# Expert up products over packed keys, per batch, in place of a seven-product scheme over features

## What was changed

The attention output of a token is its 256 weights over packed keys (8 heads by 32) times the packed values of its batch. The kernel after does not form it for the experts: for each batch it multiplies the packed values by the up weights of a group (`wp`, 256 by 512), and the up product is that matrix by the attention weights. The seven-product scheme goes, with its operands and copies, and so do the turning of the attention weights on TensorE and the product that attended. Scores come out with keys on partitions and are turned by VectorE in blocks of 32. Groups 1 to 7 run as tiles of 384 tokens; the down product goes block by block, each with its four slices. A tile is two units of 192 tokens; where they are of different batches, the up matmuls have 192 columns. The packed operand of a weight product holds a pair of heads of two batches, so four products serve two batches. The weight products are done in the tiles ahead of their use. The last four groups multiply as before.

```diff
+def pieces(tile):
+    (b0, u0), (b1, u1) = divmod(2 * tile, UNITS), divmod(2 * tile + 1, UNITS)
+    if b0 == b1:
+        return [(b0, u0 * UT, 2 * UT, 0)]
+    return [(b0, u0 * UT, UT, 0), (b1, u1 * UT, UT, UT)]
...
+        def weight_products(group, tile):
+            if tile < 2:
+                return [(2 * i, group, 1, 2 * tile + i) for i in range(2)]
+            if tile >= TILES - 2 and not (isinstance(group, int) and group + 1 == MOE_GROUPS):
+                return [(2 * i, group + 1, 0, 2 * (tile - TILES + 2) + i) for i in range(2)]
+            return []
...
             def scores2(b, u):
...
-                for k in range(2):
-                    for pair in range(PAIRS):
-                        c = 2 * u + k
-                        mm = nc.tensor.matmul(
-                            bank[0:SC, S2_BANK[min(b, 1)][u], k * 256 + pair * 64:k * 256 + (pair + 1) * 64],
-                            qT[min(b, 1)][:, pair, c * SC:(c + 1) * SC], pp_t[b % 2][:, pair, :],
-                            start=True, stop=True)
+                for pair in range(PAIRS):
+                    mm = nc.tensor.matmul(
+                        bank[rows_of(b, pair), S2_BANK[min(b, 1)][u], (pair // 2) * UT:(pair // 2 + 1) * UT],
+                        pp_t[b % 2][:, pair, :], qT[min(b, 1)][:, pair, u * UT:(u + 1) * UT], start=True, stop=True)
...
-            def turn_a2(b, u):
...
-            def attend(b, u):
...
+            def weight_product(s, pair, to):
+                g, hh = pair // 2, pair % 2
+                p_hi, p_lo = ppt_hi[:, s, g, 2 * hh:2 * hh + 2, :], ppt_lo[:, s, g, 2 * hh:2 * hh + 2, :]
+                p_hi, p_lo = p_hi.rearrange("p a m -> p (a m)"), p_lo.rearrange("p a m -> p (a m)")
+                nc.tensor.matmul(to, p_hi, up_hi[0][:, pair, :], start=True, stop=False)
+                nc.tensor.matmul(to, p_hi, up_lo[0][:, pair, :], start=False, stop=False)
+                nc.tensor.matmul(to, p_lo, up_hi[0][:, pair, :], start=False, stop=True).then_inc(w_formed, 1)
...
+            def up(tile, f, to):
+                parts = pieces(tile)
+                for b, first, width, column in parts:
+                    tokens = slice(first, first + width)
+                    dest = to[:, column:column + width]
+                    for g in range(KEY_TILES):
+                        w_hi, w_lo = wp_hi[b][:, g, f * P:(f + 1) * P], wp_lo[b][:, g, f * P:(f + 1) * P]
+                        nc.tensor.matmul(dest, w_hi, a2_hi[b][:, g, tokens], start=(g == 0), stop=False)
+                        nc.tensor.matmul(dest, w_hi, a2_lo[b][:, g, tokens], start=False, stop=False)
+                        mm = nc.tensor.matmul(dest, w_lo, a2_hi[b][:, g, tokens], start=False,
+                                              stop=(g == KEY_TILES - 1))
                 mm.then_inc(up_done, 1)
...
+            def expert_tile(group, par, tile):
+                step, blocks = steps_before(group, tile), blocks_before(group, tile)
+                if tile % 3 == 0:
+                    pe.wait_ge(wp_split, PAIRS * BATCH + 2 * (product_index(group, tile // 3, PAIRS - 1) + 1))
+                if tile == 0:
+                    pe.wait_ge(row_split, (group + 1) * SLICES)
+                for f in range(SLICES):
+                    pe.wait_ge(h_split, step - SLICES + f + 1)
+                    up(tile, f, bank[:, H_BANK + f, 0:TILE])
+                for j in range(BLOCKS):
+                    for at_block, of_group, s, pair in weight_products(group, tile):
+                        if at_block == j:
+                            pe.wait_ge(wp_split, PAIRS * BATCH + 2 * product_index(of_group, s, pair))
+                            pe.wait_ge(row_split, of_group * SLICES + pair + 1)
+                            weight_product(s, pair, bank[:, WP_LATER_BANK, :])
+                    turns = early_turns(group, tile)
+                    if j < len(turns):
+                        pe.wait_ge(block_added, blocks_before(MOE_GROUPS - 1, 0) + turns[j] + 1)
+                        turn_block(turns[j])
+                    pe.wait_ge(block_added, blocks - BLOCKS + j + 1)
+                    for f in range(SLICES):
+                        if j == 0:
+                            pe.wait_ge(h_split, step + f + 1)
+                        down(par, f, j)
...
-            def quad_up_products(q, chunk):
...
-                def product(n, moving):
...
-            def quad(q, chunk, turn=None):
...
+            def later_high(group, s, pair, at_bank):
+                act.wait_ge(w_formed, PAIRS * BATCH + product_index(group, s, pair) + 1)
+                for odd in range(2):
+                    product_high(2 * s + odd, pair, at_bank)
...
+            for group in range(1, MOE_GROUPS):
+                for tile in range(TILES):
+                    for f in range(SLICES):
+                        relu_low(steps_before(group, tile) + f, f, H_BANK + f)
+                    products, turns = weight_products(group, tile), early_turns(group, tile)
+                    for j in range(BLOCKS):
+                        for at_block, of_group, s, pair in products:
+                            if at_block == j:
+                                later_low(of_group, s, pair, WP_LATER_BANK)
+                        if j < len(turns):
+                            block_low(turns[j])
+                        if j == 0 and 1 <= tile <= SLICES:
+                            weight_row_low(group + 1, tile - 1)
+                        add_block(group, tile, j)
```

More of the change, by code:

```diff
@@ L44 @@
 TILES = TOKENS // TILE
[L45 removed]
 ALL_BLOCKS = TOKENS // P
 GROUP_STEPS = TILES * SLICES
[L48 to L50 removed]
+STAGES = 2
 WARM_UP = 14
+UNITS = 3
+UT = SEQ // UNITS
+KEY_CHUNKS = SEQ // P
+KEY_REST = SEQ - KEY_CHUNKS * P
+HALF = SEQ // 2
+UNIT_BLOCKS = 2 * UT // PACK
+FIRST_STAGE = {1: -1, 2: 10, 3: 21}
+STAGES_OF_BATCH = 11
+ROW_STEP = 16
+PACKED_STEP = GROUP_STEPS - PAIRS
 WIDE = 512
@@ L60 @@
 WIDE_H_BANK = (6, 7, 4, 5)
[L61 to L94, removed]
+FIRST_TURN_TILE = 2
+EARLY_TURNS = 3 * (TILES - FIRST_TURN_TILE)
 FFN_TURNS = 3
@@ L101, in stages_at, with rows_of, pair_bank, product_index @@
     return [(b, half_step - f) for b, f in FIRST_STAGE.items() if 0 <= half_step - f < STAGES_OF_BATCH]
-def build_program(nc, q_t, k_t, v_s, v_r, p_t, probs, weights, quad_up, quad_down, out):
+def pieces(tile):
[3 more added lines that the diff above has]
+    return [(b0, u0 * UT, UT, 0), (b1, u1 * UT, UT, UT)]
+def rows_of(batch, pair):
+    half = (pair % 2) ^ (batch % 2)
+    return slice(64 * half, 64 * half + 64)
+def pair_bank(step):
+    return (3, 4, 5, 3)[step]
+def product_index(group, s, pair):
+    return ((group - 1) * 2 + s) * PAIRS + pair
+def build_program(nc, q_t, k_t, v_s, v_r, p_t, probs, weights, out):
     ctx = ExitStack()
@@ new lines, in build_program @@
+        sq = [sb(f"sq{i}", "hidden", (2 * SLICES + i) * hb, [P, WIDE]) for i in range(2)]
+        th = [sb(f"th{i}", "hidden", (2 * SLICES + 2 + i) * hb, [P, WIDE]) for i in range(2)]
+        ts_ = [sb(f"ts{i}", "hidden", i * hb, [P, WIDE]) for i in range(SLICES)]
+        scratch = 4096
+        a2b = KEY_TILES * SEQ * 4
+        wpb = KEY_TILES * GROUP_F * 4
+        zone = [scratch + b * 2 * (a2b + wpb) for b in range(BATCH)]
+        assert zone[BATCH - 1] + 2 * (a2b + wpb) == 2 * KD * TOKENS * 4
@@ L313, in ffn_steps_before, with steps_before @@
             return (group - MOE_GROUPS) * WIDE_STEPS + tile * SLICES
[L315 to L322, removed]
+        def steps_before(group, tile):
+            if isinstance(group, int) and group >= MOE_GROUPS:
+                return GROUP_STEPS * MOE_GROUPS + ffn_steps_before(group, tile)
+            return group * GROUP_STEPS + tile * SLICES
         def first_block(tile):
@@ L438, in _ @@
+            sp.wait_ge(row_split, SLICES)
             for slot in range(STAGES):
-                load_row(2, slot, slot)
+                load_row(1, slot, slot)
             for row in range(STAGES, SLICES):
                 sp.wait_ge(row_split, SLICES + row - 1)
-                load_row(2, row, row % STAGES)
-            for group in range(3, 5):
+                load_row(1, row, row % STAGES)
+            for group in range(2, GROUPS):
                 for row in range(SLICES):
-                    sp.wait_ge(row_split, (group - 1) * SLICES + row - 1)
+                    sp.wait_ge(row_split, group * SLICES + row - 1)
@@ L612, in attend @@
-            def attend(b, u):
-                n = UNITS * b + u
-                pe.wait_ge(a2T_ready, n + 1)
-                if b >= 1 and u >= 1 or n == 2:
-                    pe.wait_ge(x_split, n)
-                for pair in range(PAIRS):
-                    g, hh = pair // 2, pair % 2
-                    mm = nc.tensor.matmul(bank[:, X_BANK[min(b, 1)][u][hh], g * UT:(g + 1) * UT],
-                                          pp[b % 2][64 * hh:64 * hh + 64, g, :],
```

(167 more changed lines are left out.)

797 lines of the change are left out of this document (261 added, 536 removed).

## What the kernel has to compute

```python
# q, k, v: (4, 8, 576, 64); p: (4, 8, 32, 64)
p_packed = softmax(p @ k.T / 8) @ v            # (4, 8, 32, 64)
out      = softmax(q @ p_packed.T / 8) @ p_packed
x = out.transpose(0, 2, 1, 3).reshape(2304, 512)
pr = domain_probs / (domain_probs.sum(-1) + 1e-9)
x = sum(pr[:, e:e+1] * (maximum(x @ w1[e], 0) @ w2[e]) for e in range(4))   # w1[e]: 512 x 1024
h = x @ w_in                                    # 512 x 2048
return (h - tanh(h)) @ w_out
```

## Baseline

| | |
|---|---|
| median of three runs | 1238.57 us (1238.5 to 1238.89) |
| the profiled execution's own time; its span | 1238.33 us; 1236.2 us |
| busy: PE, PEld, DVE, ACT, POOL | 1226.8, 1081.3, 849.9, 536.7, 392.1 us |
| chain that ended last | PE 97%, DVE 2% |
| first matmul of group 0; first of the 42 rounds | 30.3 us; 177.69 us |
| PE, DVE, ACT busy in 300 to 400 us | 100.00, 60.49, 43.02 us |
| PE, DVE, ACT busy in 90 to 140 us (group 0) | 50.00, 29.31, 13.62 us |
| PE, DVE, ACT busy in 860 to 1000 us (last layer) | 140.00, 107.21, 69.74 us |
| granted TensorE clock in these windows | 1.00 |

### One profiled run, no edit

One profiled execution on the slowest core, in us unless ns is written; L12 is line 12 of the kernel. 1 busy time (PEld: TensorE's weight loads), 2 busy tenths in 40 slices (PEclk: granted clock), 3 DMA queues, 4 the chain that ended last, 5 costly groups with the idle time before them and its releaser, 6 DMA issues.

```text
span 1236.2 us, 18523 instructions
## 1 busy us (share of the span) xinstructions
PE 1226.8 (99%) x6343; PEld 1081.3 (87%) x6343; DVE 849.9 (69%) x1409; ACT 536.7 (43%) x1159; POOL 392.1 (32%) x477
## 2 busy tenths in 40 slices
PE   8999999999999999999999999999999999999998
PEld 6888899999999999999999999998898888888887
DVE  6645586777666677766666666667877787777767
ACT  3322244444444445444444444434544445354434
POOL 2100045666555566655555555520000000000000
PEclk9999999999999999999999999999999999999999
DMA  8321011122111111211122221110000000100011
GB/s 311 112 78 73 1 34 68 68 68 68 68 68 68 68 62 59 68 68 68 68 86 86 86 86 68 68 51 18 18 34 12 23 32 3 34 1 1 34 68 52
DMA packets 20538, 74.44 MB, mean 60 GB/s; under 512 B 2304, under 2 KB 2304, under 8 KB 19072
## 3 DMA queue, kind: packets, MB, share of 16 engines
q1 hardware_dynamic: 20480, 73.71, 16.9%
HBM read 68.98 MB, written 4.72 MB: 60 GB/s over the span
## 4 chain that ended last, share of the span: by engine, by line
PE 97%; DVE 2%; ACT 0%; issue 0%; POOL 0%; POOLq 0%; DVEq 0%
PE bank L821 9%; PE bank L820 9%; PE bank L819 9%; PE bank L788 8%; PE bank L785 8%; PE bank L787 8%; PE bank L757 5%; PE bank L749 5%; PE bank L747 5%; PE bank L748 5%; PE bank L759 5%; PE bank L758 5%; PE bank L702 1%; PE bank L686 1%; PE bank L704 1%; PE bank L703 1%
## 5 line engine op out<-in xcount | busy, mean ns | idle before, releaser
L1439 DVE SCALAR_TENSOR_TENSOR acc<-bank,pn,acc 128x512 f32<-128x512 f32 x252 | 180.8, 746 | 89.7 <-PE bank L821 89.5
L479 POOL TENSOR_TENSOR op_sum<-quad_up_raw 128x256 f32<-128x256 f32 x84 | 83.5, 994 | 371.3 <-PE bank L788 251.0
L819 PE MATMUL bank<-quad_down_hi,part_hi 128*128 128x512 f32 x504 | 197.2, 391 | 0.0
L821 PE MATMUL bank<-quad_down_hi,part_lo 128*128 128x512 f32 x504 | 196.8, 390 | 0.0
L820 PE MATMUL bank<-quad_down_lo,part_hi 128*128 128x512 f32 x504 | 196.6, 390 | 0.0
L1049 ACT ACTIVATE quad_down_hi<-quad_down_raw 128x512 fp32r<-128x512 f32 x84 | 52.9, 629 | 252.2 <-PE bank L821 252.2
L485 POOL TENSOR_TENSOR op_lo<-op_sum,op_hi 128x256 fp32r<-128x256 f32 x168 | 126.1, 782 | 0.0
L1397 DVE TENSOR_TENSOR bank<-bank,part_copy 128x384 f32<-128x384 f32 x126 | 71.4, 566 | 78.9 <-PE bank L788 78.0
L747 PE MATMUL bank<-x_hi,up_hi 128*128 (+2 forms) x320 | 117.8, 368 | 0.0
L749 PE MATMUL bank<-x_hi,up_lo 128*128 (+2 forms) x320 | 117.6, 368 | 0.0
L748 PE MATMUL bank<-x_lo,up_hi 128*128 (+2 forms) x320 | 117.5, 367 | 0.0
(11 more groups left out here) (140 smaller groups left out, 2555.1 us busy)
## 6 DMA issues: line engine op xcount, KB each, us to landing
quad_up_raw<-quad_up SPq DMA_DIRECT2D x42, 512.0 KB, 3.2
quad_down_raw<-quad_down SPq DMA_DIRECT2D x42, 512.0 KB, 3.2
stage<-weights SPq DMA_DIRECT2D x14, 512.0 KB, 3.2
qT<-q_t SPq DMA_DIRECT2D x4, 1152.0 KB, 7.3
vS<-v_s SPq DMA_DIRECT2D x4, 1024.0 KB, 6.1
kT<-k_t SPq DMA_DIRECT2D x3, 1152.0 KB, 6.7
out<-acc SPq DMA_DIRECT2D x3, 1024.0 KB, 4.3
out<-acc SPq DMA_DIRECT2D x6, 256.0 KB, 2.0
```

Of the source, the lines that this page charges most:

```text
L819: nc.tensor.matmul(to, s_hi, w_hi, start=(f == 0), stop=False)
L821: mm = nc.tensor.matmul(to, s_lo, w_hi, start=False, stop=(f == 1))
L1439: nc.vector.scalar_tensor_tensor(out=acc[:, i, :], in0=bank[:, n % 4, :], scalar=prob[:, i, expert:expert + 1], in1=acc[:, i, :], op0=ALU. ...
```

## Timing with the edit

Run time went down by 4.8%.

The kernel after took 1179.55 us (median of 4 runs, 1174.51 to 1180.01) beside 1238.53 us before: a ratio of 0.9515, 95% interval 0.9489 to 0.9541. It is faster by 59 us, where I had forecast 101.

What follows compares the result with a forecast made beforehand. The prediction took TensorE, by the sum of matmuls issued, to bound the kernel where the change acts. 1238.6 - 78 (groups 1 to 7) - 25 (first group) + 2 (waits at group starts) = 1138 us, range 1120 to 1160.

Steps and rivals of the forecast that it cites:

- 25 less: First group: 148 to about 123 us; up loses 22, turning and attending some 13, scores 5; products return 12, waits add 3.
- the 120 counted: First group: TensorE's own matmul work after the change, within the forecast of about 123 us that includes 3 for waits.
- 577 us, waits at group starts included: Groups 1 to 7 after: 82.5 us each, 575 us without products the last does not need, plus 2 for waits.
- that of a 192-column matmul: Up steps of tiles that cross a batch: 12 matmuls at 0.92/8 = 0.115 us, so 1.38 us a step, not 1.05.
- Its sum for these groups before: Groups 1 to 7 before: 42 rounds of 42 products at 0.175 and 36 down matmuls at 0.228, 653 us in all.
- 3 us for waits: First group: allowance for waits added within its forecast fall from 148 to about 123 us.
- the relay per tile of the later groups: Per tile, VectorE's remainders and additions take 8.6 us under at least 12.4 us of matmuls, so VectorE follows.
- relays that don't fit: Every one of 42 tiles waits 2.6 us at first down block or for weight products: 110 us back, 1246; slower: 0.03.

## Review

### Why the prediction was wrong

**Main cause.** The change made the kernel 59 us faster and not 101, because the first group of 512 expert features, through which the attention of three batches runs, got longer by 17.1 us (147.4 to 164.5) where I had forecast 25 less. TensorE idled 30.7 us of it, 1.7 before: 28.4 in waits that the profile puts down to ScalarE and VectorE, and 2.4 in one for which it names no releaser, but which ended 0.1 us after a VectorE remainder. And its matmuls took 133.7 us instead of the 120 counted, at a mean granted clock of 0.89 (1.00 before). Six kernels bear this out. With ScalarE's and VectorE's queues in another order and no other instruction, 1172.3 us instead of 1179.6; with a finished tile also stored earlier, 1164.3; with the old order and 10 us of VectorE's softmax work left out, 1166.4; with the up matmuls of this group issued twice, 27 us more of them, 1191.3, a cost of 12; with the idle time filled by unused transposes, 1172.2; with most of these together, 1151.0.

**Where it was right.** The other seven expert groups were to take 577 us, waits at group starts included, and took 579.7. The steps between matmuls held (0.175 us at 384 columns, 0.228 at 512), and that of a 192-column matmul, read from attention as 0.115, was 0.110: 11 steps in 1.21 us. Its sum for these groups before was 653 us and they took 658.3: it leaves out 48 transposes of result blocks for the last layer that run there, before as after, so the difference (78.6 us, forecast 76) did not suffer. For the time after, that omission and the step taken too long for 192 columns partly cancel. Products, rounding, remainders and additions fitted under the matmuls there, and TensorE was busy 578.7 of 579.7 us. The last layer and the start moved by 0.9 and 1.7 us.

**The step that failed.** I subtracted the removed matmuls of the first group from its 148 us and added 3 us for waits, where 30.7 us of idle time came. That subtraction holds only while TensorE stays the one that the others wait for. Before, it was just that: 145.7 us busy in 147.4. I tested the relay per tile of the later groups (8.6 us of VectorE under 12.4 of matmuls) and carried the verdict over to the first group, where attention stands in the same queues. VectorE's busy time rose there only from 90.3 to 99.0 us, which looks harmless beside 164.5. But the cover shrank from 146 to some 120 us, and a relay of softmax, product, rounding and remainder must pass through two in-order queues in each batch.

**What the waits were.** Three times TensorE stood 3.0 to 3.7 us ahead of the third weight product of a batch, as ScalarE had queued an exponential ahead of rounding the first product. Three times it stood 2.6 to 4.4 us ahead of the first down block of a tile, as VectorE had queued the storing of the finished tile behind attention or remainders. Once it stood 5.8 us for the exponential of batch 1. Changing the order alone, of the rounding and of the storing, turned 30.7 us of idle time into 19.5. With 10 us of softmax work left out as well, and transposes in the 5.8 us wait, 10.1 us were left; 4.6 of those 9.4 us are the transposes themselves. Order and length of the relay both count. The amount of VectorE's work over the group does not set the time: with 99.2 us of it in place of 99.0, the new order took 15 us off the kernel. Over short stretches VectorE was all but full, 9.0 of the 10 us from 32 to 42, where the 5.8 us wait arose; no run took that wait away other than by filling it.

**The clock.** The prediction did not name the clock and counted every matmul at its step at full clock, as before. In the first group the trace has 384-column matmuls 0.32 us apart instead of 0.175 after idle stretches, near the lower of the two levels (1.2 against 2.4 GHz). Filling the idle time with transposes, whose output nobody reads, took the granted clock from 0.89 to 0.96 and the group from 164.5 to 158.3 us. So the clock is a real loss of some 6 us there, and the consequence of the waits. Four executions of the kernel after point the same way: three at a mean granted clock of 0.984 took 1179.1 to 1180.0 us, the fourth, at 0.990, took 1174.5. The Trainium skill ("TensorE: Matmul & The Clock Gate", "HAM oscillation — how this bites in real kernels") tells of the same pattern with waits for DMA: idle gaps between bursts of matmuls send the clock down, and the next burst starts slow. The trace agrees, with waits for ScalarE and VectorE as the gaps.

**The way in which it might have ended slower.** I named relays that don't fit, but put them at every tile of the expert groups, 2.6 us each. They were right in kind and wrong in place: in the later groups TensorE idled 1.1 us in all, ahead of the first of them 0.9, and all the rest lay in the first group.

### What to carry to other kernels

When TensorE's work is cut in a stage where it was the bound, recount each handover of that stage against the new, shorter cover: the chain of the other engines from the matmul that starts it to the one that waits for its end, in the order in which the in-order queues hold it. VectorE's busy share of 60% gave no sign of it here, and a verdict from a quieter stage did not carry over. Put what a matmul waits for ahead of what is merely next in the same queue, and take idle time at two prices, its length and the slower clock behind it.

### What the hardware showed beside that

GpSimd, with four remainders of 128x512 in the first group, slowed some of VectorE's instructions and not others. The kernel after, VectorE and GpSimd in the timeline:

```profile
35.77 2.49 POOL L407 TENSOR_TENSOR down_lo<-stage,down_hi 128x512 fp32r<-128x512 f32 x2 [12.43 <-ACT down_hi L819]
35.79 1.28 DVE L1004 TENSOR_SCALAR r<-s 128x12 f32<-128x12 f32 x1
37.11 0.23 DVE L1006 RECIPROCAL r<-r 128x12 f32<-128x12 f32 x1
37.37 1.31 DVE L1008 TENSOR_TENSOR a<-a,r 128x384 f32<-128x384 f32 x1
38.22 2.80 POOL L407 TENSOR_TENSOR down_lo<-early_row,down_hi 128x512 fp32r<-128x512 f32 x2
38.71 0.58 DVE L1013 STREAM_TRANSPOSE a2T<-a 128x384 f32<-128x384 f32 x1
...
39.88 1.56 DVE L1020 TENSOR_TENSOR a_lo<-a2T,a_hi 128x384 fp32r<-128x384 f32 x1
```

L1004, L1008 and L1020 take 0.17, 0.56 and 0.56 us with GpSimd idle; here they took 2.9 us more together, and they stand ahead of the exponential for which TensorE waited 5.8 us. The reciprocal (L1006, 0.23) and the turning (L1013, 0.58) were not slowed. The Trainium skill ("SBUF — State Buffer", "SBUF: two separate sides") says that VectorE and GpSimd share one pair of ports, which one instruction holds to its end, and that VectorE wants it in a two-port mode or, against a GpSimd instruction that reads SBUF, with two inputs in SBUF. The trace agrees as to L1008 and L1020, which have two inputs in SBUF; whether L1004, with one, ran in such a mode the trace does not show. The kernel before had such an overlap too (VectorE instructions of 1.02 and 1.43 us beside GpSimd's first remainders). No run took the GpSimd work away, so what it costs the kernel is not shown.
